# First weights split by ScalarE and accumulating transfers alone, eight chunks ahead of the first block

## The diff under test

The products of TensorE and the copies of `w1_low` are gone. All 16 chunks of the first layer are split by `w_high`, `w_neg` and `add_raw`, chunks 0 to 7 ahead of the first block and the others later. The warm-up products at the start go from 26 to 5, and some are put into the steps. VectorE does the second scan after the first decayed queries, and the order inside the steps is changed.

```diff
-BY_PE = 5
+AT_ONCE = 8
-SPLITS1 = {1: (5,), 3: (6, 7), 5: (8,), 7: (9, 10), 9: (11, 12), 11: (13, 14), 13: (15,)}
+SPLITS1 = {1: (8,), 3: (9,), 5: (10,), 7: (11, 12), 9: (13,), 11: (14,), 13: (15,)}
...
 # GpSimd
+            for f in range(AT_ONCE):
+                add_raw(0, f)
...
 # the list of loads
             load_w(0, 4)
+            load_w(0, 5)
             load_alpha(5)
             load_kq(5)
+            lay_x(0)
+            load_w(0, 6)
             lay_x(1)
-            load_w(0, 5)
+            load_w(0, 7)
             lay_x(2)
             lay_x(3)
...
 # TensorE
-            keep_warm(26)
+            keep_warm(5)
             for j in range(PAIRS):
                 e.matmul(Y4[:, j, :], IDENT[:, :], ONES[:, :], start=True, stop=True)
             transpose_k(0)
-            keep_warm(5)
+            keep_warm(6)
             for c in range(SPT + 1):
                 scores(c)
                 y_begin(c)
-                if c < SPT:
+                if c == SPT - 1:
+                    y_end(c)
+                    new_state(c)
+                elif c < SPT:
                     new_state(c)
                     y_end(c)
+                if c < SPT:
                     transpose_k(c + 1)
-                if c == 0:
-                    keep_warm(4)
-                for f in ((), (0,), (1,), (2, 3), ())[c]:
-                    split_w(f)
+                    keep_warm((4, 3, 3, 10)[c])
...
 # ScalarE
             inverse_decay(0)
+            copy_kt(0)
             inverse_decay(1)
-            copy_kt(0)
-            inverse_decay(2)
             x_high(0)
             copy_kt(1)
             w_high(0, 0)
-            inverse_decay(3)
+            w_neg(0, 0)
+            inverse_decay(2)
+            w_high(0, 1)
             x_high(1)
             copy_kt(2)
-            w_high(0, 1)
-            inverse_decay(4)
-            w1_low(0)
+            w_neg(0, 1)
+            w_high(0, 2)
+            inverse_decay(3)
+            w_neg(0, 2)
             x_high(2)
             copy_kt(3)
-            w_high(0, 2)
             w_high(0, 3)
-            w1_low(1)
+            w_neg(0, 3)
+            inverse_decay(4)
+            w_high(0, 4)
             x_high(3)
             copy_kt(4)
-            w1_low(2)
...
-            w1_low(3)
+            w_neg(0, 4)
+            w_high(0, 5)
             inverse_decay(5)
+            w_neg(0, 5)
...
-            w_high(0, 4)
+            for f in range(6, AT_ONCE):
+                w_high(0, f)
+                w_neg(0, f)
...
 # VectorE
             scan(0)
-            scan(1)
             decayed_k(0)
             newton_a(0)
             newton_b(0)
             decayed_q(0)
-            for c in range(SPT - 1):
-                scan(c + 2)
+            for c in range(SPT):
+                scan(c + 1)
                 mask(c, 1)
                 mask(c, 0)
+                decayed_k(c + 1)
                 newton_a(c + 1)
-                decayed_k(c + 1)
                 newton_b(c + 1)
+                if c == SPT - 1:
+                    x_low(c)
                 decayed_state(c + 1)
-                decayed_q(c + 1)
-                x_low(c)
-            newton_a(SPT)
-            newton_b(SPT)
-            mask(SPT - 1, 1)
-            mask(SPT - 1, 0)
-            decayed_k(SPT)
-            x_low(SPT - 1)
-            decayed_state(SPT)
+                if c < SPT - 1:
+                    decayed_q(c + 1)
+                    x_low(c)
             decayed_q(SPT)
```

More of the change, by code:

```diff
@@ L47 @@
 neg_a abs_b decayed_kt near_one inv_decay decayed_q scanned decayed_state masked0 masked1 x_low x_laid
-ln_decay exp_decay k_copied x_high w_high w_neg w_low neg_ident w_apart w1_low
+ln_decay exp_decay k_copied x_high w_high w_neg w_low
 k_turned scored state_made y_begun y_made hidden summed
@@ L109, in build @@
         IDENT = sb("IDENT", [P, P])
-        MINUS = sb("MINUS", [P, P], F32R)
         CF = sb("CF", [P, 6])
@@ L142, in by_engine @@
         def by_engine(m, f):
-            return f in BY_DVE if m else f < BY_PE
+            return m and f in BY_DVE
         def h_bank(n):
@@ L149, in h_bank @@
             return bank[3 + (n - FREE) % 5] if n < BLOCKS else bank[4 + n % 4]
-        def apart(f):
-            return PS[:, 2:4, 0:D_MODEL] if f % 2 else PS[:, 0:2, 0:D_MODEL]
         Y4 = Y.rearrange("p (a n) -> p a n", a=PAIRS)
@@ L189, in add_raw @@
             def add_raw(m, f):
-                e.wait_ge(S["w_neg"], FB - BY_PE + BY_DMA.index(f) + 1 if m else f - BY_PE + 1)
+                e.wait_ge(S["w_neg"], FB + BY_DMA.index(f) + 1 if m else f + 1)
                 e.dma_start(WL[:, f, :], w[m, f], accum_op=ALU.add).then_inc(s_wl[f], 16)
+            for f in range(AT_ONCE):
+                add_raw(0, f)
             for n in range(BLOCKS):
@@ L273, in sync_program @@
             load_v(4)
-            lay_x(0)
             load_w(0, 4)
+            load_w(0, 5)
             load_alpha(5)
             load_kq(5)
+            lay_x(0)
+            load_w(0, 6)
             lay_x(1)
-            load_w(0, 5)
+            load_w(0, 7)
             lay_x(2)
@@ L282, in sync_program @@
             load_alpha(6)
-            load_w(0, 6)
-            load_w(0, 7)
             load_v(5)
@@ L399, in y_end @@
                 m.then_inc(S["y_made"], 1)
[L401 to L410, removed]
             def block_in(n):
@@ L415, in block_in @@
                 if m == 0:
[L416 to L419, removed]
+                    e.wait_ge(s_wl[f], 16)
                     e.wait_ge(S["x_laid"], 96 * (i + 1) * SPT)
@@ L430, in block_in @@
                     else:
-                        e.wait_ge(s_wl[f], 16 if f < BY_PE else 32)
+                        e.wait_ge(s_wl[f], 32)
                     e.wait_ge(S["x2_low"], i - TILES + 1)
@@ L450, in block_out @@
                     e.wait_ge(S["p_made"], BLOCKS)
-                elif n == 0:
-                    e.wait_ge(S["w1_low"], BY_PE)
-                elif f == 0 and m == 0:
+                elif f == 0 and m == 0 and i:
                     e.wait_ge(S["x2_out"], i)
@@ L489, in tensor_program @@
                 block_in(n)
-                if n == 0:
-                    split_w(4)
                 if n >= 6:
@@ L556, in w_high @@
                 e.activation(WH[:, f, :], (LOW if by_engine(m, f) else RAW)[:, f, :], ACT.Copy).then_inc(S["w_high"], 1)
-            def w1_low(f):
-                e.wait_ge(S["w_apart"], f + 1)
-                e.activation(WL[:, f, :].rearrange("p (a n) -> p a n", a=2), apart(f), ACT.Copy).then_inc(S["w1_low"], 1)
             def w_neg(m, f):
@@ L631, in scalar_program @@
             e.preload_act_table_set("natural_log_exp_and_others")
-            e.wait_ge(S["ident"], 1)
-            e.activation(MINUS[:, :], IDENT[:, :], ACT.Copy, scale=-1.0).then_inc(S["neg_ident"], 1)
             inverse_decay(0)
+            copy_kt(0)
             inverse_decay(1)
-            copy_kt(0)
-            inverse_decay(2)
             x_high(0)
@@ L671, in scalar_program @@
                 rational(n)
-                if n == 0:
-                    w1_low(4)
                 for f in SPLITS1.get(n + 1, ()):
```

## The program it belongs to

```python
# q, k, v, alpha: 4 x 8 x 768 x 48 (batch, heads, sequence, features)
for t in range(S):
    state = alpha[:, :, t, :, None] * state + einsum('bhd,bhe->bhde', k[:, :, t], v[:, :, t])
    y[:, :, t] = einsum('bhd,bhde->bhe', q[:, :, t], state)
x = y.transpose(0, 2, 1, 3).reshape(3072, 384)
h = x @ w_in                                   # 384 x 2048
P = a[0] + a[1]*h + a[2]*h**2 + a[3]*h**3
Q = 1.0 + abs(b[0])*abs(h) + abs(b[1])*h**2
x = (P / (Q + 1e-6)) @ w_out                   # 2048 x 384
h = x @ w_in2
out = (h * tanh(log1p(exp(h)))) @ w_out2
```

## Where the time went without the edit

| what | value |
|---|---|
| median of three runs | 936.12 us (935.39 to 936.39) |
| profiled execution, its time and its span | 936.02 us, 934.3 us |
| TensorE matmuls busy, share of the span | 912.2 us, 98% |
| VectorE busy | 867.0 us, 93% |
| ScalarE busy | 672.7 us, 72% |

### One profiled run, no edit

How to read it: one execution, slowest core, us unless ns; L and a number is a source line. 1 busy time by engine, 2 the same in 40 slices (tenths; PEclk the granted TensorE clock), 3 DMA queues, 4 the chain that set the end, 5 groups by cost and what they waited for, 6 DMA issues and landing times.

```text
span 934.3 us, 14107 instructions
## 1 busy us (share of the span) xinstructions
PE 912.2 (98%) x5132; PEld 742.9 (80%) x5132; DVE 867.0 (93%) x1017; ACT 672.7 (72%) x849; POOL 143.9 (15%) x129
## 2 busy tenths in 40 slices
PE   8979899999999999999999999999999999999997
PEld 7757788877888778787888878888888888888886
DVE  6789899999999999999889999999999999999996
ACT  4599988887888888778898997565565555655553
POOL 0033322222222222222223221000000000000000
PEclk9998999999999999999999999999999999999999
DMA  8767632223222422310213385010010010000000
GB/s 272 214 135 187 128 87 65 61 59 89 55 57 57 119 66 68 90 46 18 85 48 140 107 197 99 4 68 1 1 67 1 1 68 1 34 0 1 35 1 34
DMA packets 42484, 66.97 MB, mean 72 GB/s; under 512 B 4784, under 2 KB 26288, under 8 KB 42416
## 3 DMA queue, kind: packets, MB, share of 16 engines
q1 hardware_dynamic: 38672, 56.97, 20.9%
q0 software_dynamic: 3168, 8.65, 5.6%
q10 hardware_dynamic: 576, 0.46, 0.2%
HBM read 47.19 MB, written 9.44 MB: 61 GB/s over the span
## 4 chain that ended last, share of the span: by engine, by line
PE 76%; DVE 11%; ACT 6%; issue 5%; POOL 1%; DMA 0%; DVEq 0%; ACTq 0%; POOLq 0%
PE PS L439 12%; PE PS L441 11%; PE PS L440 11%; PE PS L459 11%; PE PS L460 11%; PE PS L461 11%; PE PS L355 2%; DVE T L850 2%; DVE T L860 2%; PE PS L383 2%; PE PS L397 2%; DVE GL L865 1%; ACT T L577 1%; PE PS L336 1%; DVE T L842 1%
## 5 line engine op out<-in xcount | busy, mean ns | idle before, releaser
L439 PE MATMUL PS<-X,WH 128*128 128x512 f32 x576 | 229.4, 398 | 8.3 <-DMA WL<-w 4.4
L441 PE MATMUL PS<-X,WL 128*128 128x512 f32 x576 | 225.3, 391 | 0.0
L440 PE MATMUL PS<-X,WH 128*128 128x512 f32 x576 | 225.2, 391 | 0.0
L459 PE MATMUL PS<-GH,WH 128*128 128x512 f32 x570 | 222.4, 390 | 1.1 <-DVE GL L865 0.5
L460 PE MATMUL PS<-GL,WH 128*128 128x512 f32 x570 | 222.0, 389 | 0.0
L461 PE MATMUL PS<-GH,WL 128*128 128x512 f32 x570 | 221.8, 389 | 0.0
L607 ACT ACTIVATE GH<-T 128x1024 fp32r<-128x1024 f32 x96 | 101.5, 1057 | 131.3 <-DVE T L860 131.0
L208 POOL TENSOR_TENSOR T<-T 128x512 f32<-128x512 f32 x96 | 123.6, 1291 | 391.2 <-DVE T L850 127.2
L439 PEld LDWEIGHTS PS<-X,WH 128*128 128x128 f32 x576 | 108.5, 188 | 34.9 <-issue 5.9
L441 PEld LDWEIGHTS PS<-X,WL 128*128 128x128 f32 x576 | 108.5, 188 | 23.1
L459 PEld LDWEIGHTS PS<-GH,WH 128*128 128x128 f32 x570 | 107.1, 188 | 24.8 <-DVE GL L865 1.4
(11 more groups left out here) (85 smaller groups left out, 1037.8 us busy)
## 6 DMA issues: line engine op xcount, KB each, us to landing
LD<-akq SPq DMA_DIRECT2D x20, 448.0 KB, 4.1
RAW<-w SPq DMA_DIRECT2D x22, 384.0 KB, 5.0
WL<-w POOLq DMA_DIRECT2D x22, 384.0 KB, 5.9
X<-XA SPq DMA_DIRECT2D x42, 144.0 KB, 2.7
x<-XO SPq DMA_DIRECT2D x6, 768.0 KB, 4.4
QK<-x SPq DMA_DIRECT2D x6, 768.0 KB, 4.3
LD<-akq SPq DMA_DIRECT2D x20, 224.0 KB, 4.3
V<-v SPq DMA_DIRECT2D x21, 192.0 KB, 4.3
```

What stands on the lines that cost most here:

```text
L439: e.matmul(h, WH[:, f, wk], XH[:, b, k, :], start=k == 0, stop=False)
L440: e.matmul(h, WH[:, f, wk], XL[:, b, k, :], start=False, stop=False)
L441: last = e.matmul(h, WL[:, f, wk], XH[:, b, k, :], start=False, stop=k == KT - 1)
L459: e.matmul(bank[j], WH[:, f, wj], GH[:, b, :], start=start, stop=False)
```

## Measured

The edit cost 0.82% of the run time.

The changed kernel takes 943.42 us (median of 4 runs, 942.38 to 945.5) against 936.11 us: 1.0082 times as long, with a 95% interval of 1.0068 to 1.0096. It is slower, by 0.8%, and clear of the noise. The profiled execution took 942.38 us, with a span of 940.6 us (934.3 before).

What follows compares the result with a forecast made beforehand. Bound by a serial VectorE, ScalarE and TensorE chain before the first block, by ScalarE from 45 to about 100 us, then by TensorE; 4 + 2.5 + 1.5 = 8 us gives 928 us, 8 times in 10 between 922 and 934.

Steps and rivals of the forecast that it cites:

- The sum: Whole kernel: 4 us before the first block, 2.5 us sure and 1.5 us perhaps after it, together 8 us faster.
- The shorter chain: Start of the kernel up to the first mask: mask 3 to 4 us earlier, then rounds of about 6 us each.
- The first activation 4 us earlier: End of the stretch before the first block: ScalarE's first activation of a block, at 44.75 us, about 4 us earlier.
- ScalarE's 6 us of extra splitting: Before the first block: eight negations and three more copies, without four PSUM copies, about 6 us more, mostly in ScalarE's waits.
- Its own rival: Rounds before the first block: TensorE's clock drops, transfers come late, 2 us a round over five; about 938 us, slower 0.07.
- ScalarE's stretch afterwards: After the first activation: less splitting for ScalarE, 2.5 us sure by the second pair of blocks, perhaps 1.5 more later.

## Review

### Why the prediction was wrong

The forecast was 928 us, 8 us faster; the kernel became 7 us slower. The sum can be checked piece by piece, since the span splits at ScalarE's first activation of a block (the first three columns are of one execution each):

| kernel | first block, us | first activation, us | span after it, us | median, us |
|---|---|---|---|---|
| before | 42.39 | 44.75 | 889.6 | 936.11 |
| changed | 51.15 | 55.36 | 885.2 | 943.42 |
| changed, first eight transfers left out | 39.76 | 42.38 | 886.0 | 929.98 |
| changed, the same bytes without adding | 48.42 | 52.64 | 886.2 | 939.24 |
| changed, loads listed as before | 45.16 | 50.93 | 885.9 | 938.5 |
| changed, six of the eight held back until x is laid | 45.52 | 49.74 | 889.3 | 936.64 |
| changed, four of the eight held back until x is laid | 46.60 | 50.82 | 885.5 | 937.58 |
| before, with the shorter chain alone | 40.54 | 42.89 | 889.8 | 934.53 |

**The main cause.** The eight accumulating transfers that now stand ahead of the first block (3.15 MB; the kernel before had none there) run on the same DMA engines as the small transfers that lay out x for that block, and these engines had little room: they were busy 0.83 of the first 41 us in the kernel before, and 1.03 of the first 45 us in the changed one. With those transfers left out and all else kept, the last wait for x fell from 13.04 to 1.66 us, the first block started 11.4 us earlier, and the kernel took 929.98 us instead of 943.42. The new order of the list of loads adds to it: 1.5 MB of loads (1440 KB) that stood behind the first laying stand ahead of it now, and the weight chunks 6 and 7, which stood behind the last laying, stand between the layings. With the list put back the first block came 6.0 us earlier, but ScalarE then waited for its chunks, and the kernel took 938.5 us. The two shares overlap and don't add up.

The Trainium skill says, on the page "DMA: Bandwidth & Descriptors", section "Issuing engines are not separate DMA queues", that transfers issued by different engines all run on the same 16 DMA engines and interleave. The trace agrees: SyncE needed 31.2 us to issue the four layings beside GpSimd's transfers and 20.7 us with the eight left out; it was 15.0 us in the kernel before. From issue to landing the pieces of the last laying took 5.0 to 6.3 us, 3.2 to 4.9 with the eight left out and 2.5 to 3.3 before.

**The shorter chain: right.** The first mask was forecast 3 to 4 us earlier and came 3.8 us earlier (9.98 for 13.79); steps of about 6 us were forecast and took 5.9. TensorE was done with its work ahead of the first block at 38.1 us, 4.3 us before the start of that block in the kernel before (42.39).

**The first activation 4 us earlier: the step that failed.** It came 10.6 us later. The forecast followed VectorE, ScalarE and TensorE from the scores to the first block and took the laying of x, the last link between them, at the pace of the kernel before. The rows gave the warning: the DMA engines were full from 10 to 20 us (share 1.04) and at 0.82 in the next ten, and the change puts eight transfers of 384 KB (3.15 MB) and the loads of two more chunks (0.79 MB) ahead of the last laying. The kernel before already had one transfer of this kind in its first 60 us (packets, MB, share of 16 engines):

```profile
q0 software_dynamic: 144, 0.39, 4.0%
```

That is 38 us of engine time for 0.39 MB, some 98 us for each MB; the changed kernel shows 84, and 54 for each MB of loads. An estimate from the two lower figures is 3.15 x 84 + 0.79 x 54 = 307 us, 19 us of all 16 engines; the kernel before left about 7 us of them idle in its first 41 us (share 0.83). Packets lengthen each other, so this gives a size and not the delay itself. The term left out of the sum was this one.

A second part of the step fell short too. The forecast put most of ScalarE's 6 us of extra splitting into its waits. With the eight transfers left out ScalarE worked without a gap from 34.81 us to its first activation at 42.38, so that it came 2.4 us earlier than before and not 4.

**Its own rival: half right.** The way to a slower kernel was named with the transfers beside the laying of x, at 938 us, but it put the price into slower steps with TensorE at its lower clock. In the profiled execution the steps were not slowed: the granted clock was 1.00 up to 40 us. The clock fell after that, as a consequence, to 0.51 (near 1.2 GHz, the lower of its two levels) from 40 to 50 us while TensorE stood idle for x, and the first block then took 4.2 us up to ScalarE's first activation instead of 2.4. That is 1.8 of the 10.6 us; the other 8.8 are the later start of the block.

**ScalarE's stretch afterwards: the size right, the place not.** 2.5 us for sure by the second pair of blocks, and perhaps 1.5 more later, were forecast from three chunks and one PSUM copy that leave the loop; the span after the first activation fell from 889.6 to 885.2 us, 4.3 us. It is nearly the same with the eight transfers left out (886.0), and with the shorter chain alone it didn't fall (889.8), so the gain comes with the new splitting. But it comes later than forecast. ScalarE's third activation in the seventh and in the thirteenth block, before:

```profile
76.75 0.76 ACT L577 ACTIVATE T<-PS,CA 128x512 f32<-128x512 f32 x1
...
112.71 0.76 ACT L577 ACTIVATE T<-PS,CA 128x512 f32<-128x512 f32 x1
```

and in the changed kernel:

```profile
86.67 0.77 ACT L553 ACTIVATE T<-PS,CA 128x512 f32<-128x512 f32 x1
...
120.00 0.76 ACT L553 ACTIVATE T<-PS,CA 128x512 f32<-128x512 f32 x1
```

Counted from the first activation, the seventh block is 0.7 us earlier and the thirteenth 3.3. The forecast let ScalarE set the pace from 45 to about 100 us; from 70 to 80 us of the kernel before it was busy 8.39 of 10 us, and TensorE all of them at a granted clock of 0.74. Whether that held the gain back isn't shown. The gain that the change is made for is there, and the loss of 10.6 us ahead of it covers it: 10.6 - 4.3 = 6.3 us, the difference of the spans.

### What to carry to other kernels

A shorter chain of engines gains only what the last transfer in it allows. Before work is moved into a prologue, add up the engine time that its transfers take there and set it against the DMA share of that stretch: at a share near 1, expect bytes that are moved ahead to delay the transfers on the path, even when another engine issues them. To hold the bulk back until the path is clear won only the loss back here: with four or six of the eight transfers held back the kernel took 937.58 or 936.64 us, and the kernel before 936.61 beside them.

### What was not expected of the hardware

- An issue on SyncE's queue is not always short: those of the layings mostly took 0.60 us before, and up to 4.83 us when the DMA engines were full, and all later issues of that queue stood behind it.
- A transfer that adds held the DMA engines for 84 us of engine time for each MB, the same transfer without adding for 64; the loads beside it took 54 and 63, so part of the difference only moved. The kernel was 4.2 us faster without adding.
- With 5 warm-up products in place of 26 the granted clock was 1.00 during the steps of the changed kernel, but it was not so each time: it fell to 0.66 from 10 to 15 us in the profiled execution with plain transfers, whose steps ran 0.8 us late, and to 0.50 from 24 to 26 us in one with transfers held back, there after TensorE had stood idle for 1.7 us.
